# Attention scores of two heads as 64-row products in the two row groups, in five rounds a pair

## The chip, the core and the metric

The kernel runs on one core of one Trainium2 chip. The metric is the device time of one execution, in microseconds (us). TensorE (PE) multiplies, with its weight loads shown apart as PEld; VectorE (DVE), ScalarE (ACT) and GpSimd (POOL) do the rest; SyncE (SP) issues most DMAs. The matmuls write to PSUM, eight banks of 512 fp32 columns in 128 partitions. Data lies otherwise in SBUF.

## What is computed

Softmax attention whose queries are averaged in twos, then a soft mixture of experts, then a two-layer block. Only the first part is touched:

```python
def _attn_ref(q, k, v):                  # batch 4, heads 8, S = 1152, D = 64
    q_pool = q.reshape(B, H, S // 2, 2, D).mean(axis=3)          # 576 queries a head
    scores = scale * np.matmul(q_pool, k.transpose(0, 1, 3, 2))
    scores = scores - np.max(scores, axis=-1, keepdims=True)
    attn = np.exp(scores)
    attn = attn / (np.sum(attn, axis=-1, keepdims=True) + 1e-09)
    return np.matmul(attn, v)
...
x = moe(attention as 2304 x 512);  return (h - tanh(h)) @ w_out,  h = x @ w_in
```

## The kernel before

Attention goes over 16 pairs of heads (`over_pairs`: pairs 0, 1, a hardware loop over 2 to 13, then 14 and 15). The 576 queries of a head are four tiles of 128 and a rest of 64; the rests of the two heads make one mixed tile (`MIX`), so a pair has nine tiles, each of 128 queries by 1152 keys. The keys are cut in three chunks (`CHUNK`) of 512, 512 and 128.

For exactness each operand is split in a high and a low part of type fp32r. A head has 64 channels, so `kT[:, h]` holds the high part of K in one half of the partitions and the low part in the other, and `qT_hi` holds the same 64 rows twice. One matmul over 128 rows gives hi.hi + hi.lo, a second one with `qT_lo` gives lo.hi + lo.lo: two matmuls a chunk and tile, four in the mixed tile (`scores`, L345 to L357). GpSimd makes these parts for the next pair (`split_q`, `split_k`, L215 to L242).

A tile then goes like this. DVE takes the row's extreme of the chunks as they come (two reductions, L553, and a small one with the partial results, L558). ACT writes the exponential of the 1152 columns to SBUF with the row's sum (`prob`, L608). PE transposes it in nine blocks of 128 (`prob_chunk`, L371), ACT copies the first four blocks (L619) and DVE the other five (L471; L469 in the mixed tile) to `probT`, and PE multiplies `probT` by V for both heads, 64 columns each, in two column groups of one PSUM bank (`pv`, L388), in two groups of tiles a pair.

The order is a table of twelve steps a pair (`SEQ`): nine tiles, one step each to transpose the next pair's Q and K, and an empty one. Steps use two slots of three banks in turn. In step s PE transposes the tile of step s-2 and, chunk by chunk between, makes the scores of step s, while DVE and ACT work on the tile of step s-1: three tiles are under way at a time. The last block of a tile (chunk 2) has no bank until DVE has copied the middle four. The matmuls with V stand at fixed steps (`PV_STEPS`), and so do the transposes of the results (`out_chunk`, L398, L400), whose sums DVE divides by (L506 to L520).

## Time and profile before

| | us |
|---|---|
| median of 3 runs | 930.46 |
| lowest and highest | 929.25, 930.73 |
| the profiled execution, whole | 927.38 |
| its span, first to last instruction | 925.5 |
| first matmul of scores, last result of attention (start) | 14.07, 593.12 |

The page counts 859.7 us of busy PE (93% of the span), 559.0 of DVE, 474.4 of ACT and 432.6 of GpSimd. A row of groups reads: line, engine, operation, output from inputs, shapes, count, then busy time and mean ns of one, then the idle time before and who ended it. A matmul's time includes its way through the array, so that the next one starts long before it ends: the pace of matmuls is read from their starts.

### The profile page before, as it was taken

How to read it: one execution, taken by the hardware profiler on the slowest of the kernel's cores; microseconds unless marked ns; L12 is line 12 of the kernel's file. 1: busy time of each engine (PE TensorE's matmuls, PEld its weight loads, DVE VectorE, ACT ScalarE, POOL GpSimd, SP SyncE). 2: the span in 40 equal slices, each digit the busy share in tenths (PEclk: the TensorE clock that was granted, in tenths of full speed). 3: DMA queues.
4: the chain of work that ended last, by engine and by line, in shares of the span. 5: the costliest groups of instructions: out<-in, count | busy, mean ns of one | idle time of the engine just before them, and what ended most of it. 6: DMA issues, size and time to landing. Idle time of an engine off the chain costs nothing. (4 is left out here: it accounts for less than half of the span.)

```text
span 925.5 us, 16088 instructions
## 1 busy us (share of the span) xinstructions
PE 859.7 (93%) x5498; PEld 624.4 (67%) x5498; DVE 559.0 (60%) x1167; ACT 474.4 (51%) x686; POOL 432.6 (47%) x277
## 2 busy tenths in 40 slices
PE   4899999999999999999999999878769999999998
PEld 4676676776666767766766766554225888888886
DVE  4676676676676666766666766450007676666763
ACT  4455455555555555555554554321009666666662
POOL 2845746746647548449448440000008644433343
PEclk9999999999999999999999999989979999999999
DMA  5443303203203113023033043706991000000000
GB/s 133 154 112 81 80 2 80 71 8 79 51 28 79 29 50 79 10 69 79 0 79 80 1 156 144 268 6 248 395 401 46 24 24 23 23 23 23 23 18 27
DMA packets 84208, 76.53 MB, mean 83 GB/s; under 512 B 42448, under 2 KB 62928, under 8 KB 83664
## 3 DMA queue, kind: packets, MB, share of 16 engines
q1 hardware_dynamic: 81840, 75.52, 26.0%
q10 hardware_dynamic: 2336, 0.59, 0.3%
q8 instruction: 20, 0.33, 0.1%
q14 instruction: 12, 0.10, 0.0%
HBM read 71.37 MB, written 4.72 MB: 82 GB/s over the span
## 5 line engine op out<-in xcount | busy, mean ns | idle before, releaser
L608 ACT ACTIVATE prob<-ps,neg_max 128x1152 f32<-128x1152 f32 x144 | 175.4, 1218 | 74.1 <-DVE spare L558 74.1
L371 PE MATMUL ps<-ident,prob 128*128 128x128 f32 x1296 | 202.8, 284 | 10.5 <-ACT prob L608 8.0
L553 DVE TENSOR_REDUCE part_neg<-ps 128x1 f32<-128x512 f32 x288 | 186.0, 683 | 25.1 <-PE ps L355 24.8
L371 PEld LDWEIGHTS ps<-ident,prob 128*128 128x128 f32 x1296 | 144.4, 141 | 82.8 <-issue 36.6
L471 DVE COPY probT<-ps 128x512 f32<-128x512 f32 (+1 forms) x256 | 124.5, 487 | 121.5 <-PE ps L371 109.7
L355 PE MATMUL ps<-kT,qT_hi 128*128 128x512 f32 (+1 forms) x480 | 176.7, 386 | 3.8 <-issue 3.1
L619 ACT ACTIVATE probT<-ps 128x512 f32<-128x512 f32 x144 | 86.1, 598 | 159.4 <-PE ps L371 157.6
L388 PE MATMUL ps<-probT,v_nat 128*64 128x256 f32 (+1 forms) x1152 | 163.8, 415 | 1.1 <-DVE probT L469 1.0
L355 PE MATMUL ps<-kT,qT_lo 128*128 128x512 f32 (+1 forms) x480 | 159.7, 356 | 0.0
L224 POOL TENSOR_TENSOR qT_hi<-q_raw,ones 64x576 fp32r<-64x576 f32 x60 | 68.5, 1142 | 168.3 <-PE ps L355 144.2
L355 PEld LDWEIGHTS ps<-kT,qT_hi 128*128 128x128 f32 x480 | 94.4, 202 | 20.4 <-issue 10.1
L388 PEld LDWEIGHTS ps<-probT,v_nat 128*64 128x64 f32 x1152 | 73.7, 136 | 48.8 <-issue 8.7
L1073 PE MATMUL ps<-w_hi,g_even 128*128 128x512 f32 x320 | 102.8, 392 | 2.1 <-POOL g_even L1157 1.9
L355 PEld LDWEIGHTS ps<-kT,qT_lo 128*128 128x128 f32 x480 | 90.8, 192 | 10.0
L230 POOL TENSOR_TENSOR qT_lo<-q_raw,qT_hi 64x576 fp32r<-64x576 f32 x60 | 84.6, 1411 | 4.7
L1073 PE MATMUL ps<-w_hi,g_odd 128*128 128x512 f32 x256 | 81.7, 390 | 0.0
L242 POOL TENSOR_TENSOR kT<-k_raw,kT 64x1152 fp32r<-64x1152 f32 x30 | 79.4, 2648 | 2.3
L1157 POOL TENSOR_TENSOR g_even<-slot,g_even 128x1024 fp32r<-128x1024 f32 x20 | 48.2, 2410 | 58.1 <-ACT g_even L1118 58.1
L238 POOL TENSOR_TENSOR kT<-k_raw,ones 64x1152 fp32r<-64x1152 f32 x30 | 63.1, 2103 | 20.3 <-ACT k_raw L571 19.2
L1073 PEld LDWEIGHTS ps<-w_hi,g_even 128*128 128x128 f32 x320 | 60.2, 188 | 15.7 <-POOL g_even L1157 3.0
L1131 ACT ACTIVATE slot<-ps 128x1024 f32<-128x1024 f32 x36 | 37.0, 1028 | 64.7 <-PE ps L1057 64.6
L1196 DVE SCALAR_TENSOR_TENSOR slot<-slot,ps 128x1024 f32<-128x1024 f32 x36 | 44.0, 1223 | 38.7 <-ACT ps L1133 38.7
(145 smaller groups left out, 1051.5 us busy)
## 6 DMA issues: line engine op xcount, KB each, us to landing
slot<-in_moe_w SPq DMA_DIRECT2D x16, 2048.0 KB, 12.6
v_nat<-in_v SPq DMA_DIRECT2D x16, 576.0 KB, 4.8
k_nat<-in_k SPq DMA_DIRECT2D x30, 288.0 KB, 4.1
q_nat<-in_q SPq DMA_DIRECT2D x32, 256.0 KB, 4.3
out<-res SPq DMA_DIRECT2D x18, 256.0 KB, 2.0
slot<-in_moe_w_in SPq DMA_DIRECT2D x2, 2048.0 KB, 20.6
slot<-in_moe_w_out SPq DMA_DIRECT2D x8, 512.0 KB, 16.7
q_nat_r<-in_q SPq DMA_DIRECT2D x32, 64.0 KB, 3.8
```

The source lines that it names most:

```text
L224: pool.tensor_tensor(qT_hi[par][half, at], q_raw[HALF[h], Q_FROM[h]:Q_FROM[h] + SQ], ones[HALF[h], :].broadcast_to([D, SQ]), ALU.mult).the ...
L230: pool.tensor_tensor(qT_lo[par][half, at], q_raw[HALF[h], Q_FROM[h]:Q_FROM[h] + SQ], qT_hi[par][HALF[h], at].bitcast(F32), ALU.subtract).t ...
L238: pool.tensor_tensor(kT[par][HALF[h], h, :], k_raw[HALF[h], :], ones[HALF[h], :].broadcast_to([D, S]), ALU.mult).then_inc(k_high, 1)
L242: pool.tensor_tensor(kT[par][HALF[1 - h], h, :], k_raw[HALF[h], :], kT[par][HALF[h], h, :].bitcast(F32), ALU.subtract).then_inc(k_low, 1)
L355: last = nc.tensor.matmul(banks[:, c, 0:k1 - k0], stationary, kT[par][:, a, k0:k1], start=(n == 0), stop=(n == len(parts) - 1))
L371: last = nc.tensor.transpose(block_at(s, kt), src[:, kt * P:(kt + 1) * P], ident[:])
L388: last = nc.tensor.matmul(ps[64 * h:64 * h + D, VBANK, 0:n], v_nat[par][:, h, kt, :], probT[g][:, kt, h, :], start=(kt == 0), stop=(kt == ...
L471: return eng_copy(probT[g][:, k0:k1, h, col:col + P], src.rearrange("p (c q) -> p c q", c=n))
L553: nc.vector.tensor_reduce(part[:, c:c + 1], slot_banks(s)[:, c, :], AX.X, ALU.min).then_inc(part_done, 1)
L608: nc.scalar.activation(prob[prob_index(par, n)][:], slot_row(s), ACT.Exp, bias=neg_max[:, n:n + 1], scale=-1.0, accum_out=sums).then_inc(e ...
L619: evac_chunk(lambda d, s_: nc.scalar.activation(d, s_, ACT.Copy), s, j, 0).then_inc(first_evac, 1)
L1073: last = nc.tensor.matmul(ps[:, 2 * HB + i, :], a[par][:, ft * CW + i * P:ft * CW + (i + 1) * P], w(ft), start=(ft == 0 and k == 0), stop= ...
```

## The change

The queries no longer stand twice in the partitions: head 0 has partitions 0 to 63, head 1 has 64 to 127, in one `qT_hi`, one `qT_lo`, and K is `kT[:, 0]` (high) and `kT[:, 1]` (low). A chunk of scores is made for both heads at once: three products over 64 rows for each head (hi.hi, hi.lo, lo.hi; lo.lo is left out), head 0 in the upper half of the array's rows and head 1 in the lower, to banks c and 3+c. The rest of Q is laid with zeros around it, so that the mixed tile is three products over 128 rows.

The table of steps goes. A pair is five rounds (`ROUND`): two tiles in four of them, the mixed one in the third. In a round every engine has the same tiles: PE makes the scores of both, DVE their extremes, ACT their exponentials, then PE transposes head 0's (to banks 0, 1, 2, which its scores have left) and head 1's (to banks 6, 5, 4), ACT copies the first four blocks of each and DVE the others. The next round's scores may be written when those copies are done (`banks_free`). Work with V and results stands ahead of the two tiles' transposes (`visit`, `PV_AT`). DVE instead of ACT copies K for the next pair, GpSimd makes the parts with four instructions a pair over 128 partitions.

On PE, at the end of a pair, one step of before (one tile scored, one transposed):

```order
L371 MATMUL ps<-ident,prob_80 128x128 x8
L355 MATMUL ps<-kT_73,qT_hi_75 128x512
L355 MATMUL ps<-kT_73,qT_lo_77 128x512
L355 MATMUL ps<-kT_73,qT_hi_75 128x512
L355 MATMUL ps<-kT_73,qT_lo_77 128x512
L371 MATMUL ps<-ident,prob_80 128x128
L355 MATMUL ps<-kT_73,qT_hi_75 128x128
L355 MATMUL ps<-kT_73,qT_lo_77 128x128
```

and the last round of a pair of the change, on PE, where x4 and x2 are products of both heads:

```order
L254 MATMUL ps<-kT_73,qT_hi_75 128x512 x4
L254 MATMUL ps<-kT_73,qT_lo_77 128x512 x2
L254 MATMUL ps<-kT_73,qT_hi_75 128x512 x4
L254 MATMUL ps<-kT_73,qT_lo_77 128x512 x2
L254 MATMUL ps<-kT_73,qT_hi_75 128x128 x4
L254 MATMUL ps<-kT_73,qT_lo_77 128x128 x2
L296 MATMUL ps<-probT_81,v_nat_71 64x320 x8
L280 MATMUL ps<-ident,prob_79 128x128 x9
L280 MATMUL ps<-ident,prob_80 128x128 x9
```

The transposes of before belong to an older tile than the scores around them; those of the change belong to the scores above them.

On DVE, a step of before:

```order
L471 COPY probT_82<-ps 128x4x128
L553 TENSOR_REDUCE part_neg<-ps 128x1 x2
L471 COPY probT_82<-ps 128x128
L558 TENSOR_SCALAR spare,neg_max<-ps,part_neg 128x128
```

and a round of the change:

```order
L391 TENSOR_REDUCE part_neg<-ps 128x1 x2
L395 TENSOR_SCALAR spare,neg_max<-ps,part_neg 128x128
L391 TENSOR_REDUCE part_neg<-ps 128x1 x2
L395 TENSOR_SCALAR spare,neg_max<-ps,part_neg 128x128
L363 COPY probT_81<-ps 128x4x128
L363 COPY probT_81<-ps 128x128
L363 COPY probT_81<-ps 128x4x128
L363 COPY probT_81<-ps 128x128
```

The copies stood between the reductions, of an older tile; now they stand behind both tiles' reductions and are of these tiles.

The diff, cut to its core:

```diff
...
-    MIX = (None, QT)
-    TILE = [(0, 0), (1, 0), (0, 1), (1, 1), MIX, (0, 2), (1, 2), (0, 3), (1, 3)]
-    G0 = 5
-    SEQ = [('T', 0), ('T', 1), ('Q', 0), ('T', 2), ('T', 3), ('T', 4), ('K', 0), ('T', 5), ('E', 0), ('T', 6), ('T', 7), ('T', 8)]
-    PV_STEPS = [{8: (0, 6), 10: (6, 14), 12: (14, 18)}, {14: (0, 2), 15: (2, 10), 18: (10, 14), 19: (14, 18)}]
-    PV_LAST = [12, 19]
-    OUT_STEP = [14, 20]
+    ROUND = (0, 1, None, 2, 3)
+    ROUNDS = len(ROUND)
+    MIX = ROUND.index(None)
+    GN = [2 * P + QR, 2 * P]
+    PV_AT = {(3, 0): (0, 0, 0, 8), (3, 1): (0, 0, 8, 10), (4, 0): (0, 0, 10, 18),
+             (0, 0): (1, 1, 0, 10), (0, 1): (1, 1, 10, 12), (1, 0): (1, 1, 12, 18)}
+    OUT_AT = {1: 0, 3: 1}
+    PV_EVAC_AT = {0: 0, 2: 1}
...
-                for copy in range(2):
-                    sp.dma_start(q_nat_r[QR * copy:QR * copy + QR].rearrange("p h a d -> p h (a d)"), q_rest[:, bass.ds(n * 2, 2), :]).then_inc(q_in, 16)
+                sp.wait_ge(rest_zero, 1)
+                for h in range(2):
+                    sp.dma_start(q_nat_r[QR * h:QR * h + QR, h].rearrange("p a d -> p (a d)"), q_rest[:, bass.ds(n * 2 + h, 1), :].rearrange("p o e -> p (o e)")).then_inc(q_in, 16)
...
-                for k, half in enumerate(HALF):
-                    wait(pool, q_high, n * 4 - 4 + h * 2 + k)
-                    pool.tensor_tensor(qT_hi[par][half, at], q_raw[HALF[h], Q_FROM[h]:Q_FROM[h] + SQ], ones[HALF[h], :].broadcast_to([D, SQ]), ALU.mult).then_inc(q_high, 1)
-            for h in range(2):
-                wait(pool, k_high, n * 2 - 2 + h)
-                pool.tensor_tensor(kT[par][HALF[h], h, :], k_raw[HALF[h], :], ones[HALF[h], :].broadcast_to([D, S]), ALU.mult).then_inc(k_high, 1)
...
+            def split_high_low(n, par):
+                pool.wait_ge(k_copied, n)
+                wait(pool, scores_full, (n - 1) * ROUNDS * NCH)
+                pool.tensor_tensor(kT[par][:, 0, :], k_raw[:], ones[:].broadcast_to([P, S]), ALU.mult).then_inc(k_high, 1)
+                pool.wait_ge(k_high, n)
+                pool.tensor_tensor(kT[par][:, 1, :], k_raw[:], kT[par][:, 0, :].bitcast(F32), ALU.subtract).then_inc(k_low, 1)
+                pool.wait_ge(q_evac, n)
+                pool.tensor_tensor(qT_hi[par][:], q_raw[:], ones[:].broadcast_to([P, QW]), ALU.mult).then_inc(q_high, 1)
+                pool.wait_ge(q_high, n)
+                pool.tensor_tensor(qT_lo[par][:], q_raw[:], qT_hi[par][:].bitcast(F32), ALU.subtract).then_inc(q_low, 1)
...
+        def turned(h, c):
+            n = (CHUNK[c][1] - CHUNK[c][0]) * P
+            return ps[:, (c, (TBANK, 5, 4)[c])[h], 0:n]
...
-            def scores(par, j, banks, c):
-                h, t = TILE[j]
-                if h is None:
-                    parts = [(qT[par][:, QT * P + QR * a:QT * P + QR * a + P], a) for qT in (qT_hi, qT_lo) for a in range(2)]
-                else:
-                    col = h * B_TILES + t * P
-                    parts = [(qT[par][:, col:col + P], h) for qT in (qT_hi, qT_lo)]
-                k0, k1 = CHUNK[c][0] * P, CHUNK[c][1] * P
-                for n, (stationary, a) in enumerate(parts):
-                    last = nc.tensor.matmul(banks[:, c, 0:k1 - k0], stationary, kT[par][:, a, k0:k1],
-                                            start=(n == 0), stop=(n == len(parts) - 1))
-                last.then_inc(scores_full, 1)
+            def scores(p, par, r, c):
+                k0, k1 = CHUNK[c][0] * P, CHUNK[c][1] * P
+                t = ROUND[r]
+                at = slice(0, P) if t is None else slice((t + 1) * P, (t + 2) * P)
+                for n, (q, part) in enumerate(((qT_hi, 0), (qT_hi, 1), (qT_lo, 0))):
+                    if t is None:
+                        last = nc.tensor.matmul(ps[:, c, 0:k1 - k0], q[par][:, at], kT[par][:, part, k0:k1], start=(n == 0), stop=(n == 2))
+                        continue
+                    for h in range(2):
+                        last = nc.tensor.matmul(ps[:, 3 * h + c, 0:k1 - k0], q[par][HALF[h], at], kT[par][HALF[h], part, k0:k1],
+                                                start=(n == 0), stop=(n == 2))
+                last.then_inc(scores_full, 1)
+            def banks_free(p, r, c, first, last):
+                before = tiles_of(p, r)
+                if c == 0:
+                    wait(pe, first_evac, before - (0 if r == MIX + 1 else 1))
+                    if r == MIX + 1 and not last:
+                        pe.wait_ge(k_copied, p + 1)
+                elif c == 1:
+                    wait(pe, second_a, p * ROUNDS + r)
+                    wait(pe, third_evac, before)
+                elif r == MIX + 1 and not last:
+                    pe.wait_ge(q_evac, p + 1)
+                elif r != MIX:
+                    wait(pe, second_b, doubles_of(p, r))
...
-            def prob_chunk(p, par, j, s, c, out_before):
-                tau = p * TILES + j
-                if c == 0:
-                    wait(pe, exp_done, tau + 1)
-                    wait(pe, first_evac, tau)
-                    if out_before is not None:
-                        wait(pe, out_evac, out_before)
-                elif c == 2:
-                    wait(pe, second_evac, tau + 1)
-                src = prob[prob_index(par, j)]
-                for kt in range(*CHUNK[c]):
-                    last = nc.tensor.transpose(block_at(s, kt), src[:, kt * P:(kt + 1) * P], ident[:])
-                last.then_inc(ptr_full, 1)
+            def turn_prob(p, r, h):
+                tau = tiles_of(p, r) + h
+                pe.wait_ge(exp_done, tau + 1)
+                for c in range(NCH):
+                    dst = turned(h, c)
+                    for n, kt in enumerate(range(*CHUNK[c])):
+                        last = nc.tensor.transpose(dst[:, n * P:(n + 1) * P], prob[h][:, kt * P:(kt + 1) * P], ident[:])
+                    last.then_inc(ptr_full, 1)
...
-                    if tile2:
-                        _, j, back = tile2
-                        out_before = None
-                        for g in range(2):
-                            for b in range(3):
-                                so = OUT_STEP[g] - STEPS * b
-                                if s - 3 <= so < s:
-                                    out_before = (p - b) * 2 + g + 1
-                        for c in (0, 1):
-                            prob_chunk(p - back, par ^ back, j, s, c, out_before)
...
-                    if job:
-                        slot_free(pe, p, s, first, last)
-                        if job == ("T", 0, 0):
-                            if first:
-                                pe.wait_ge(first_kl, 1)
-                                pe.wait_ge(first_ql, 2)
-                                pe.wait_ge(zeroed, 8)
-                            wait(pe, k_low, p * 2)
-                            wait(pe, q_low, p * 4)
-                        fill(0)
-                        fill(1)
-                    if tile2:
-                        prob_chunk(p - back, par ^ back, j, s, 2, None)
-                    if job:
-                        fill(2)
-                    for g, b, (lo, hi) in groups_at(s, PV_STEPS, first, last):
-                        pv(p - b, par ^ b, g, lo, hi)
+            def body(p, par, first, last):
+                for r in range(ROUNDS):
+                    for c in range(NCH):
+                        banks_free(p, r, c, first, last)
+                        if r == 0 and c == 0:
+                            if first:
+                                pe.wait_ge(first_kl, 1)
+                                pe.wait_ge(first_ql, 1)
+                            wait(pe, k_low, p)
+                            wait(pe, q_low, p)
+                        scores(p, par, r, c)
+                    wait(pe, first_evac, tiles_of(p, r))
+                    if r == MIX and not last:
+                        wait(pe, second_b, doubles_of(p, r))
+                        turn_q_rest(p + 1, ps[:, TBANK - 1, BANK - P:BANK])
+                        turn_k_and_q(p + 1, q_row)
+                    if r in OUT_AT and not first:
+                        turn_out(p - 1, OUT_AT[r])
+                    visit(p, par, r, 0, first)
+                    turn_prob(p, r, 0)
+                    visit(p, par, r, 1, first)
+                    if r != MIX:
+                        if r in OUT_AT and not first:
+                            pe.wait_ge(out_evac, (p - 1) * 2 + OUT_AT[r] + 1)
+                        turn_prob(p, r, 1)
+                if last:
+                    wait(pe, first_evac, tiles_of(p, ROUNDS))
+                    turn_out(p, 0)
+                    pv(p, par, 1, 0, len(PV_ORDER))
+                    pe.wait_ge(out_evac, p * 2 + 1)
+                    turn_out(p, 1)
+            def visit(p, par, r, n, first):
+                if (r, n) in PV_AT:
+                    g, back, lo, hi = PV_AT[r, n]
+                    if not (back and first):
+                        pv(p - back, par ^ back, g, lo, hi)
...
+            def body(p, par, first, last):
+                for r in range(ROUNDS):
+                    tau = tiles_of(p, r)
+                    for h in range(heads_of(r)):
+                        maximum(p, r, h)
+                    if r == 0 and not first:
+                        invert(p - 1, par ^ 1)
+                    if r in OUT_AT and not first:
+                        result(p - 1, OUT_AT[r])
+                    if r == MIX and not last:
+                        dve.wait_ge(ktr_full, p + 2)
+                        wait(dve, k_low, p)
+                        nc.vector.tensor_copy(k_raw[:], k_row).then_inc(k_copied, 1)
+                    group_free(dve, p, r)
+                    dve.wait_ge(ptr_full, tau * NCH + 2)
+                    evac(nc.vector.tensor_copy, r, 0, 1).then_inc(second_a, 1)
+                    dve.wait_ge(ptr_full, tau * NCH + 3)
+                    evac(nc.vector.tensor_copy, r, 0, 2).then_inc(third_evac, 1)
+                    if r != MIX:
+                        dve.wait_ge(ptr_full, tau * NCH + NCH + 2)
+                        evac(nc.vector.tensor_copy, r, 1, 1).then_inc(second_b, 1)
+                        dve.wait_ge(ptr_full, tau * NCH + NCH + 3)
+                        evac(nc.vector.tensor_copy, r, 1, 2).then_inc(third_evac, 1)
...
-                    t2 = job_at(s, 2, first, last)
-                    if t2 and t2[0] == "T":
-                        _, j, back = t2
-                        pp = p - back
-                        group_read(act, pp, j)
-                        act.wait_ge(ptr_full, (pp * TILES + j) * NCH + 1)
-                        evac_chunk(lambda d, s_: nc.scalar.activation(d, s_, ACT.Copy), s, j, 0).then_inc(first_evac, 1)
-                    prev = job_at(s, 1, first, last)
-                    if prev:
-                        kind, n, back = prev
-                        t3 = job_at(s, 3, first, last)
-                        if kind != "T" and t3 and t3[0] == "T":
-                            wait(act, third_evac, (p - t3[2]) * TILES + t3[1] + 1)
-                        consume(kind, n, p - back, par ^ back, s - 1)
+            def exponential(p, par, r, h):
+                tau = tiles_of(p, r) + h
+                j = tiles_of(0, r) + h
+                act.wait_ge(neg_done, tau + 1)
+                if h == 0:
+                    wait(act, ptr_full, (tau - (0 if r == MIX + 1 else 1)) * NCH)
+                else:
+                    wait(act, ptr_full, (tau - (2 if r == MIX + 1 else 1)) * NCH)
+                if r == MIX:
+                    wait(act, mix_in, p * 32 - 32)
+                    sums = mix_sum[par][:, 0:1]
+                else:
+                    sums = row_sum[par][:, ROUND[r], h:h + 1]
+                if j == 0:
+                    wait(act, inv_done, p - 1)
+                row = flat[:, 3 * h * BANK:3 * h * BANK + S]
+                nc.scalar.activation(prob[h][:], row, ACT.Exp, bias=neg_max[:, j:j + 1], scale=-1.0, accum_out=sums).then_inc(exp_done, 1)
+            def body(p, par, first, last):
+                for r in range(ROUNDS):
+                    tau = tiles_of(p, r)
+                    if r in PV_EVAC_AT and not first:
+                        empty_v(p - 1, PV_EVAC_AT[r])
+                    for h in range(heads_of(r)):
+                        exponential(p, par, r, h)
+                    group_free(act, p, r)
+                    act.wait_ge(ptr_full, tau * NCH + 1)
+                    evac(copy, r, 0, 0).then_inc(first_evac, 1)
+                    if r == MIX:
+                        if not last:
+                            act.wait_ge(qtr_full, p + 2)
+                            act.wait_ge(k_copied, p + 1)
+                            wait(act, q_low, p)
+                            nc.scalar.activation(q_raw[:], q_row, ACT.Copy, scale=EXP_SCALE).then_inc(q_evac, 1)
+                    else:
+                        act.wait_ge(ptr_full, tau * NCH + NCH + 1)
+                        evac(copy, r, 1, 0).then_inc(first_evac, 1)
...
```

## Rows read from the trace of the kernel before

**Rows 1.** Busy time of the engines in two stretches (us, instructions), the granted clock, DMA

```profile
core 0: us, PE busy (x) PEld busy (x) DVE busy (x) ACT busy (x) POOL busy (x), PEclk, DMA share, GB/s
110.00:145.00 35.00, 33.89 (x233) 24.32 (x229) 23.50 (x59) 18.42 (x32) 20.94 (x14) 1.00 0.19 48
...
618.00:622.00 4.00, 2.33 (x13) 1.20 (x17) 3.06 (x6) 1.38 (x3) 0.00 (x0) 0.50 0.00 0
```

**Rows 2.** One line's instructions: the reciprocal on DVE, one a pair

```profile
L508 DVE RECIPROCAL row_inv<-row_den x16: 216/217/218, 55.9 to 588.0; 128x10 f32<-128x10 f32 x16
```

**Rows 3.** Timeline of PE: start us, us, what [idle before <- who ended it]

```profile
300.00 1.30 PE L388 MATMUL ps<-probT,v_nat 128*64 128x320 f32 x8
301.23 1.10 PE L371 MATMUL ps<-ident,prob 128*128 128x128 f32 x8
302.08 0.48 PE L355 MATMUL ps<-kT,qT_hi 128*128 128x512 f32 x1
302.40 0.39 PE L355 MATMUL ps<-kT,qT_lo 128*128 128x512 f32 x1
302.63 0.40 PE L355 MATMUL ps<-kT,qT_hi 128*128 128x512 f32 x1
302.86 0.39 PE L355 MATMUL ps<-kT,qT_lo 128*128 128x512 f32 x1
303.11 0.33 PE L371 MATMUL ps<-ident,prob 128*128 128x128 f32 x1
303.20 0.31 PE L355 MATMUL ps<-kT,qT_hi 128*128 128x128 f32 x1
303.34 0.27 PE L355 MATMUL ps<-kT,qT_lo 128*128 128x128 f32 x1
303.78 1.09 PE L371 MATMUL ps<-ident,prob 128*128 128x128 f32 x8 [0.17 <-ACT prob L608]
```

**Rows 4.** Timeline of DVE

```profile
302.37 0.69 DVE L471 COPY probT<-ps 128x512 f32<-128x512 f32 x1 [1.10 <-PE ps L371]
302.97 1.28 DVE L553 TENSOR_REDUCE part_neg<-ps 128x1 f32<-128x512 f32 x2
304.17 0.28 DVE L471 COPY probT<-ps 128x128 f32<-128x128 f32 x1
...
304.98 0.69 DVE L471 COPY probT<-ps 128x512 f32<-128x512 f32 x1 [0.17 <-PE ps L371]
...
311.94 1.29 DVE L553 TENSOR_REDUCE part_neg<-ps 128x1 f32<-128x512 f32 x2 [1.38 <-PE ps L355]
313.36 0.41 DVE L558 TENSOR_SCALAR_CACHE_REDUCE spare<-ps,part_neg 128x128 f32<-128x128 f32 x1
313.70 0.08 DVE L558 DVE_READ_ACCUMULATOR spare<-ps,part_neg 128x1 f32 x1
```

**Rows 5.** Timeline of ACT

```profile
302.42 1.22 ACT L608 ACTIVATE prob<-ps,neg_max 128x1152 f32<-128x1152 f32 x1
303.53 0.20 ACT L608 ACTIVATION_READ_ACCUMULATOR prob<-ps,neg_max 128x1 f32 x1
304.47 0.60 ACT L619 ACTIVATE probT<-ps 128x512 f32<-128x512 f32 x1 [0.75 <-PE ps L371]
...
313.82 1.23 ACT L608 ACTIVATE prob<-ps,neg_max 128x1152 f32<-128x1152 f32 x1 [0.19 <-DVE spare L558]
```

**Rows 6.** Timeline of PE, where scores follow products with V

```profile
309.29 1.95 PE L388 MATMUL ps<-probT,v_nat 128*64 128x256 f32 x16
311.17 0.50 PE L355 MATMUL ps<-kT,qT_hi 128*128 128x512 f32 x1
311.50 0.39 PE L355 MATMUL ps<-kT,qT_lo 128*128 128x512 f32 x1
```

**Rows 7.** Timeline of PE in the first pair

```profile
14.63 0.63 PE L355 MATMUL ps<-kT,qT_lo 128*128 128x512 f32 x1
15.06 0.63 PE L355 MATMUL ps<-kT,qT_hi 128*128 128x512 f32 x1
```

**Rows 8.** Timeline of PE and DVE at the end of attention

```profile
588.06 4.11 PE L388 MATMUL ps<-probT,v_nat 128*64 128x256 f32 x36
592.64 0.44 PE L398 MATMUL ps<-ident,outT 128*128 128x128 f32 x2 [0.47 <-ACT outT L633]
...
593.12 0.42 DVE L515 TENSOR_TENSOR x<-ps,row_inv 128x256 f32<-128x256 f32 x1 [4.23 <-PE ps L398]
```

**Rows 9.** Timeline of GpSimd: the parts of the next pair's Q and K

```profile
309.19 4.80 POOL L224 TENSOR_TENSOR qT_hi<-q_raw,ones 64x576 fp32r<-64x576 f32 x4 [12.06 <-PE ps L355]
```

398 lines of the change are left out of this document (113 added, 285 removed).

## The prediction

> **What bounds the kernel now.** I read the stretches first. In a steady stretch of attention PE is busy 33.89 of 35 us at full clock, DVE 23.50, ACT 18.42, GpSimd 20.94 [rows 1]. So PE sets the pace there. The reciprocal, once a pair, starts first at 55.9 and last at 588.0 [rows 2]: 532.1 / 15 = 35.5 us a pair, and 16 pairs are three fifths of the span. Then the timeline of PE, by its starts [rows 3]: products of scores over 512 columns start 0.23 apart (302.40, 302.63, 302.86), those over 128 columns 0.14; eight transposes take 1.09 less the last one's 0.27, so 0.11 to 0.12 each. The idle gap of 0.17 before 303.78 shows how little PE waits: while it works, DVE and ACT work on other tiles. That overlap is what the change gives up, so I also read how long each hand-over takes [rows 3 to 5].
>
> **What PE saves.** Before, a tile is four products of 0.23 and two of 0.14, 1.2 us, and the mixed one 8 x 0.23 + 4 x 0.12 = 2.3: 8 x 1.2 + 2.3 = 11.9 us a pair. After, if the two heads' products run side by side, a round is six pairs of 0.235 and three of 0.13, 1.8 us, and the mixed one 6 x 0.235 + 3 x 0.12 = 1.75: 8.95 us. That saves 2.95. No row shows row groups. The nearest are the products with V in two column groups: four such pairs of fp32 records take 1.30 us for 320 columns [rows 3], (1.30 - 0.43) / 3 = 0.29 a pair of records, twice 320 columns at 2.4 GHz for two products at once. So groups do run side by side, and I take that for rows too; the other end is one after the other (below). Changing the kind of group costs: after 16 records with V scores start 0.31 after the last one and the next 0.33 later, where 0.21 and 0.23 would do [rows 6], 0.2 in all. Some four more such changes a pair, to row groups and back, are 0.5 to 0.8. So PE's work falls by some 2.3 us a pair.
>
> The Trainium skill (TensorEngine Tiling (Array Packing), PSUM Bottleneck) says that tiling speeds up TensorE but not the emptying of PSUM, which may then be the bound. The trace has no row for it yet; DVE's 23.50 of 35 us would allow it. By PE's work alone the pair would be 33.2 us, by what the emptying allows it is the loop that follows.
>
> **What the new order costs: the loop of a round.** PE's next scores wait for copies of the transposes, which wait for the exponentials, which wait for DVE, which waits for the scores. I follow one round from the moment DVE has copied head 1's last block, us of each step:
> - PE starts the second chunk's products 0.05 later (302.37 + 0.69 = 303.06, PE 303.11). The last of three pairs starts 0.55 on (0.32 + 0.23), takes 0.39 and DVE starts 0.05 after (311.50 + 0.39 = 311.89, DVE 311.94): 1.04. The first chunk was made while the copies ran. [rows 3, 4, 6]
> - Head 0: reduction of that chunk 0.69, 0.14 until the small one (311.94 + 1.29 to 313.36), which is read out 0.42 after its start: 1.25 [rows 4]. The third chunk is there by then.
> - Head 1: two reductions 1.28, 0.14, 0.42: 1.84 [rows 4]. Nothing hides these; before, they ran beside PE's other tiles.
> - ACT starts 0.04 later (313.78, 313.82), and the exponential with its sum takes 1.31 (302.42 to 303.73): 1.35 [rows 4, 5]. Head 0's ran beside DVE.
> - PE starts the transposes 0.05 later (303.78), and DVE has the middle four at 304.98: 1.25 [rows 3, 4].
> - DVE copies them in 0.60 and the last block in 0.28: 0.88 [rows 4].
>
> Sum: 1.04 + 1.25 + 1.84 + 1.35 + 1.25 + 0.88 = 7.61 us. PE has 1.8 of scores, 2.0 of transposes and up to 2.6 of products with V in it, under 7, so it waits.
>
> The products with V stand in the wait for head 0's exponential. With the second copy's end at 0, scores are done at 1.1 and head 0's transposes are due at 0.05 + 0.99 + 1.25 + 1.35 + 0.05 = 3.7. Ten products with V of 256 columns are ten pairs of records, 2.1 and 0.3 to get back, 3.5 in all: hidden. Eight of 320 columns are 2.3: hidden, but with the results' transposes ahead (round 3) they end 0.1 late. If that cover were gone, each tenth would be paid once a round.
>
> **The mixed round and the one behind it.** The mixed tile's exponential starts as head 0's would, 4.4 after head 1's transposes began, and its transposes at 5.8 (counted from there). The next first chunk waits for ACT: 0.69 until ACT has four blocks (303.78 to 304.47), 0.60, 0.05, so it starts at 7.1. The second chunk follows at 7.9 as DVE ends (5.8 + 1.2 + 0.88), reductions can start at 8.8; then 1.25, 1.84, 1.35 and 0.05 give 13.3, and 13.4 with the late V work. K's and Q's 14 transposes (1.6 us) and DVE's copy of K (two to three times its 0.69 for 512 columns) fall into waits; if not, 13.4 becomes 14. GpSimd's four instructions of 4.80 us for Q [rows 9] become one each over twice the partitions; it has 15 us and more, and is not waited for.
>
> **The sum.** A pair is 3 x 7.61 + 13.4 = 36.2 us, against 35.5. Head: the first scores start some 0.5 later than at 14.07, since K is copied whole, and the first round runs at the low clock, 0.43 a product [rows 7]: its transposes of head 1 start at 22.0. The second pair's start at 58.8 (0.6 for the low clock), the last pair's at 58.8 + 14 x 36.2 = 565.6, its last round's at 565.6 + 28.6 = 594.2. Tail: the last group's V work, 5.46 us from its start to the last result (588.06 to 593.54 [rows 8]), now waits for the last copy, 2.25 after: the end is at 601.9, before 593.5. That is 8.4 us later. The rest of the program is as it was. From 927.4 of the profiled execution I get 935.8, and with the 3.1 by which the median of the runs lies above it, **939 us**. Each of some nine hand-overs a round may be 0.02 off, or 0.2 a round, 0.8 a pair: 13 us either way, 926 to 952.
>
> **The rivals.**
> - **PE keeps the pace** (faster). Were a double round under 7.0 us, the saved 2.3 would count: 33.2 a pair, 16 x 2.3 = 37, 893 us. For it: PE's 33.89 of 35. Against it: DVE's 3.09 and 0.88, ACT's 1.35 and PE's 1.25 in a row leave 0.4 for scores. It takes a reduction or an exponential that starts before I think it can.
> - **Weight loads of the two row groups go one after the other.** A load of 128 columns paces the transposes, 0.11 each [rows 3]; two are 0.22 a pair, as long as the products over 512 columns, but the short chunk then takes 0.66 for 0.39. With the first pair's second load 0.11 late that makes 0.11 a round and puts V work past its cover by 0.1 to 0.2: 1.0 a pair, 15 us: 954. The Trainium skill (TensorEngine Tiling (Array Packing), Key Properties) says that different tiles load and multiply in parallel; by that this rival falls, and no row here shows it for rows.
> - **The row groups don't run side by side.** Six products of 0.235 a chunk: the second chunk comes 1.1 later, V work ends 0.2 late: 1.3 a double round, 5.2 a pair, 83 us: 1020. It would be the change not doing what it says.
> - **The clock falls.** At 1.2 GHz products take 0.43, and a round some 2 us more: over 1050. The clock fell where PE was busy 2.33 of 4 us [rows 1]; here it has about 30 of 36 us in waits under 2 us.
>
> **How the numbers follow.** Chances: the loop as worked out 0.55 (939), PE's pace 0.10 (893), serial loads 0.17 (954), serial groups 0.06 (1020), the clock 0.04, something unnamed 0.08. The range must leave out the two far cases and PE's pace, which are 0.20, but some of my hand-overs may all be short: 915 to 962. 0.2% of 930.5 is 1.9 us, about what runs of this kernel can tell from no change. Faster: 0.10, 0.11 of the loop's lower end, 0.03 unnamed, 0.24. Same: 0.08. Slower: 0.68.
>
> **What would show it.** Right: on PE, idle before the transposes of `prob` put down to ACT and before the second chunk's scores put down to DVE, together over 3 us a pair, where before there is 0.17 here and there; PE's busy share near 85% in attention; DVE's reductions of head 1 straight behind head 0's with no wait; row products of a pair starting within 0.01 us; full clock. Wrong: double rounds of 7.0 us or under, or starts of the two heads' products 0.1 or more apart (loads), or 0.2 (groups), or a clock of 0.5 in attention. My forecast fails if a link of the loop is not there: if PE writes the next scores before DVE's last copy, or head 1's reductions start before head 0's end.

## The result

The changed kernel takes **941.23 us**, median of 4 runs (939.98 to 945.81), against 929.86 for the kernel before (4 runs, 928.15 to 930.73). The ratio is 1.0134, with a 95% interval of 1.0096 to 1.0171: slower by 1.3%. Its profiled execution took 941.38 us, with a span of 939.3.

Busy time and instructions over the whole span, from the page of the kernel after:

```profile
PE 835.1 (89%) x5819; PEld 597.5 (64%) x5819; DVE 589.2 (63%) x1176; ACT 456.2 (49%) x665; POOL 248.7 (26%) x154
```

The same stretch as in [rows 1], in the kernel after:

```profile
core 0: us, PE busy (x) PEld busy (x) DVE busy (x) ACT busy (x) POOL busy (x), PEclk, DMA share, GB/s
110.00:145.00 35.00, 32.50 (x251) 22.72 (x252) 24.56 (x59) 16.64 (x28) 9.21 (x6) 1.00 0.20 52
```

PE's busy share fell from 33.89 to 32.50 of 35 us and GpSimd's from 20.94 to 9.21, while DVE's rose from 23.50 to 24.56. No engine is now busy all the time. The costliest groups of attention (busy us, mean ns | idle before, and who ended most of it):

```profile
L480 ACT ACTIVATE prob<-ps,neg_max 128x1152 f32<-128x1152 f32 x144 | 175.9, 1222 | 268.8 <-DVE spare L395 268.8
L280 PE MATMUL ps<-ident,prob 128*128 128x128 f32 x1296 | 175.3, 281 | 51.0 <-ACT prob L480 49.6
L254 PE MATMUL ps<-kT,qT_hi 64*128 64x512 f32 (+1 forms) x768 | 118.0, 377 | 8.0 <-DVE qT_lo L380 2.6
```

ACT waits 268.8 us for DVE's last reduction and PE waits 51.0 us before the transposes of `prob`, nearly all of it for ACT. This is a loop through three engines, not one full engine. The reciprocal, once a pair, as in [rows 2]:

```profile
L403 DVE RECIPROCAL row_inv<-row_den x16: 216/217/219, 58.7 to 602.3; 128x10 f32<-128x10 f32 x16
```

543.6 / 15 is 36.24 us a pair where it was 35.47. The last pair, which fetches and transposes nothing for a next one, is shorter in both kernels. So below I use the mean spacing from the third reciprocal to the thirteenth, "the spacing": 35.59 before, **36.56** after. The 15 intervals between the 16 reciprocals grew by 11.5 us in sum, of the 14.0 by which the profiled executions differ.

**One double round of the loop.** PE in the kernel after (start us, us, what, idle before and who ended it), to be set beside [rows 3] and [rows 6]:

```profile
309.10 0.73 PE L254 MATMUL ps<-kT,qT_hi 64*128 64x512 f32 x4
309.66 0.40 PE L254 MATMUL ps<-kT,qT_lo 64*128 64x512 f32 x2
310.13 0.72 PE L254 MATMUL ps<-kT,qT_hi 64*128 64x512 f32 x4
310.67 0.42 PE L254 MATMUL ps<-kT,qT_lo 64*128 64x512 f32 x2
310.90 0.36 PE L254 MATMUL ps<-kT,qT_hi 64*128 64x128 f32 x4
311.07 0.30 PE L254 MATMUL ps<-kT,qT_lo 64*128 64x128 f32 x2
311.30 2.38 PE L296 MATMUL ps<-probT,v_nat 128*64 128x256 f32 x20
313.92 1.20 PE L280 MATMUL ps<-ident,prob 128*128 128x128 f32 x9 [0.24 <-ACT prob L480]
...
315.63 1.20 PE L280 MATMUL ps<-ident,prob 128*128 128x128 f32 x9
```

DVE in the same round, to be set beside [rows 4]:

```profile
309.09 0.89 DVE L363 COPY probT<-ps 128x512 f32<-128x512 f32 x2 [0.77 <-PE ps L280]
310.10 0.69 DVE L391 TENSOR_REDUCE part_neg<-ps 128x1 f32<-128x512 f32 x1
311.13 0.69 DVE L391 TENSOR_REDUCE part_neg<-ps 128x1 f32<-128x512 f32 x1 [0.34 <-PE ps L254]
311.96 0.41 DVE L395 TENSOR_SCALAR_CACHE_REDUCE spare<-ps,part_neg 128x128 f32<-128x128 f32 x1
312.30 0.08 DVE L395 DVE_READ_ACCUMULATOR spare<-ps,part_neg 128x1 f32 x1
312.30 1.28 DVE L391 TENSOR_REDUCE part_neg<-ps 128x1 f32<-128x512 f32 x2
313.72 0.41 DVE L395 TENSOR_SCALAR_CACHE_REDUCE spare<-ps,part_neg 128x128 f32<-128x128 f32 x1
...
316.76 0.89 DVE L363 COPY probT<-ps 128x512 f32<-128x512 f32 x2 [0.83 <-PE ps L280]
```

ACT's exponentials, to be set beside [rows 5]:

```profile
312.55 1.22 ACT L480 ACTIVATE prob<-ps,neg_max 128x1152 f32<-128x1152 f32 x1 [2.96 <-DVE spare L395]
314.25 1.22 ACT L480 ACTIVATE prob<-ps,neg_max 128x1152 f32<-128x1152 f32 x1 [0.39 <-DVE spare L395]
```

The reader can walk it. DVE's copies end at 309.98 (309.09 + 0.89). PE's second chunk starts at 310.13, DVE reduces it from 311.13 and takes head 0's small chunk at 311.96. It then takes head 1's two large chunks from 312.30 and its small one at 313.72, which is read out at 314.13. ACT starts head 1's exponential at 314.25, its transposes start at 315.63, and DVE's next copies run from 316.76 to 317.65. That is 7.67 us for a double round, 309.98 to 317.65.

### The profile page after: what moved, and what is told of

It is laid out like the page before. It is cut to its first block and busy times, and to the rows that moved or that the text cites. A ratio compares the mean times of both kernels' runs of the same rounds, so it can differ in the third digit from the quotient of the medians.

```text
span 939.3 us, 16591 instructions
## 1 busy us (share of the span) xinstructions
PE 835.1 (89%) x5819; PEld 597.5 (64%) x5819; DVE 589.2 (63%) x1176; ACT 456.2 (49%) x665; POOL 248.7 (26%) x154
## 5 line engine op out<-in xcount | busy, mean ns | idle before, releaser
L480 ACT ACTIVATE prob<-ps,neg_max 128x1152 f32<-128x1152 f32 x144 | 175.9, 1222 | 268.8 <-DVE spare L395 268.8
L280 PE MATMUL ps<-ident,prob 128*128 128x128 f32 x1296 | 175.3, 281 | 51.0 <-ACT prob L480 49.6
L363 DVE COPY probT<-ps 128x512 f32<-128x512 f32 (+1 forms) x256 | 113.7, 486 | 96.3 <-PE ps L280 96.3
L208 POOL TENSOR_TENSOR kT<-k_raw,ones 128x1152 fp32r<-128x1152 f32 x15 | 31.6, 2107 | 363.5 <-DVE k_raw L432 363.5
L254 PE MATMUL ps<-kT,qT_hi 64*128 64x512 f32 (+1 forms) x768 | 118.0, 377 | 8.0 <-DVE qT_lo L380 2.6
L254 PEld LDWEIGHTS ps<-kT,qT_hi 64*128 64x128 f32 x768 | 68.7, 186 | 45.7 <-issue 29.9
L254 PE MATMUL ps<-kT,qT_lo 64*128 64x512 f32 (+1 forms) x384 | 71.5, 354 | 0.0
L395 DVE TENSOR_SCALAR_CACHE_REDUCE spare<-ps,part_neg 128x128 f32<-128x128 f32 x144 | 59.0, 409 | 17.1 <-issue 0.5
L1078 DVE COPY_PREDICATED slot<-slot,ps 128x1024 f32<-128x1024 uint32 x36 | 49.3, 1368 | 21.9 <-DVE slot L1071 20.3
L948 PE MATMUL ps<-w_lo,g_even 128*128 128x512 f32 x160 | 62.5, 390 | 0.0
L948 PEld LDWEIGHTS ps<-w_hi,g_odd 128*128 128x128 f32 x256 | 48.1, 188 | 9.8
```

The lines of the kernel that those rows point to most:

```text
L254: last = nc.tensor.matmul(ps[:, 3 * h + c, 0:k1 - k0], q[par][HALF[h], at], kT[par][HALF[h], part, k0:k1], start=(n == 0), stop=(n == 2))
L280: last = nc.tensor.transpose(dst[:, n * P:(n + 1) * P], prob[h][:, kt * P:(kt + 1) * P], ident[:])
L363: return copy(probT[g][:, k0:k1, h, col:col + P], src.rearrange("p (c q) -> p c q", c=n))
L395: nc.vector.tensor_scalar(spare[:], ps[:, 3 * h + 2, 0:P], part[:, 0:1], part[:, 1:2], ALU.min, ALU.min, accum_out=neg_max[:, j:j + 1]).th ...
L480: nc.scalar.activation(prob[h][:], row, ACT.Exp, bias=neg_max[:, j:j + 1], scale=-1.0, accum_out=sums).then_inc(exp_done, 1)
L948: last = nc.tensor.matmul(ps[:, 2 * HB + i, :], a[par][:, ft * CW + i * P:ft * CW + (i + 1) * P], w(ft), start=(ft == 0 and k == 0), stop= ...
```

## The experiments

The two theories. **The loop**: copies, scores, maxima, exponential and transposes follow one another, and only what stands in that chain counts. **PE's pace**: PE's work counts as before, and something of the change made it dearer. In the table the ratio is to the kernel before in the same session (medians 928.5, 928.46, 929.39 and 928.74).

| kernel | edit | us, median | ratio (95%) | spacing |
|---|---|---|---|---|
| before | | 929.86 | | 35.59 |
| after | | 941.23 | 1.0134 (1.0096–1.0171) | 36.56 |
| e1 | after, 4 of 9 key blocks of V left out | 944.02 | 1.0160 (1.0138–1.0182) | 36.43 |
| e2 | before, the same | 882.16 | 0.9505 (0.9486–0.9524) | 32.47 |
| e3 | after, `qT_lo` products left out | 923.85 | 0.9951 (0.9928–0.9974) | 35.27 |
| e4 | after, ACT empties head 1's middle chunk | 918.63 | 0.9892 (0.9844–0.9939) | 35.06 |
| e5 | after, both heads' reductions interleaved | 941.28 | 1.0125 (1.0078–1.0173) | 36.43 |
| e6 | e5, V work moved | 925.30 | 0.9983 (0.9955–1.0011) | 35.32 |
| e7 | e4 and e6 | 916.05 | 0.9854 (0.9824–0.9883) | 34.91 |
| e8 | after, 0.4 us more on DVE a round | 973.80 | 1.0471 (1.0438–1.0504) | 38.17 |
| e9 | before, the same | 939.00 | 1.0100 (1.0070–1.0130) | 36.15 |
| e10 | e4, V work moved | 918.53 | 0.9867 (0.9831–0.9902) | 34.77 |
| e11 | e10, PE filled in one wait | 918.95 | 0.9861 (0.9825–0.9897) | 34.78 |
| e12 | e7, PE filled in one wait | 915.29 | 0.9847 (0.9821–0.9873) | 34.91 |

### Less work for PE: e1, e2

The products with V of every second block of keys are left out, so the output lacks those blocks' part. In both kernels:

```
 for kt in ...:
+    if kt % 2:
+        continue
```

> The changed kernel with 8 of the 18 products with V of each group left out (odd blocks of keys), so that its attention is not the reference's. PE has 16 pairs of records less a pair of heads, 8 x 0.267 + 8 x 0.21 = 3.8 us. Theory 'loop' (the chain scores, DVE, ACT, transposes, DVE paces a round, and PE waits in it): these products stand in waits; only round 3 ends 0.3 late in the trace, so 16 x 0.3 and 1.7 in the tail go, 7 us: about 934. Rival 'PE's work' (what PE has to do with its changes of groups paces): 16 x 3.8 = 61 us less, about 880.

> The kernel before with the same products left out. PE was busy 33.9 of 35 us there, so its work should count: both theories expect most of 61 us less, 870 to 900, less only where DVE and ACT come next. If this gains no more than the changed kernel does, PE did not set the pace before either.

Before, the spacing falls by 3.13 us, of the 3.8 us of work left out, and the time by 46 us. After, it falls by 0.13, and the time does not fall (944.02, of runs from 941.49 to 944.48, where 934 was expected). The last round of a pair on PE, in after:

```profile
303.85 2.37 PE L296 MATMUL ps<-probT,v_nat 128*64 128x320 f32 x16
306.31 1.20 PE L280 MATMUL ps<-ident,prob 128*128 128x128 f32 x9
307.96 1.20 PE L280 MATMUL ps<-ident,prob 128*128 128x128 f32 x9 [0.46 <-ACT prob L480]
```

and in e1:

```profile
303.08 1.30 PE L298 MATMUL ps<-probT,v_nat 128*64 128x320 f32 x8
305.54 1.20 PE L280 MATMUL ps<-ident,prob 128*128 128x128 f32 x9 [1.16 <-ACT prob L482]
307.19 1.20 PE L280 MATMUL ps<-ident,prob 128*128 128x128 f32 x9 [0.46 <-ACT prob L482]
```

The work left out has turned into idle time, 1.16 before 305.54 where after has none before 306.31. From the start of the products with V to the transposes it is 2.46 us in both, and 1.65 from there to the second head's. So PE set the pace before and does not set it after. The rise of e1's time lies behind attention: its last reciprocal comes 0.8 us earlier than after's (601.5, 602.3), and the rest of its span is 3.8 us longer. From there to 640 us the mean granted clock was 0.80 in e1 and 0.91 in after, whose profiled runs had 0.978 and 0.985 in all. The same work at a lower clock would be the cause, but no run shows it alone.

### More work for DVE: e8, e9

```
+    nc.vector.memset(idle[:], 0.0)      # idle: 128x512, read by nobody; head 1 only
     tensor_reduce(part_neg[:, ...], ps[:, ...], ...)
```

> The changed kernel with one more operation on DVE, a memset of 128 x 512 to a tile that nobody reads, ahead of head 1's reductions in each double round; d is what it takes, 0.3 to 0.5 us by the 0.17 of a 128 x 128 one. Theory 'loop': head 1's reductions are in the chain with no slack, so 64 x d, 19 to 32 us more: 960 to 973. Rival 'PE's work': DVE is busy 63% only and the operation is hidden, within 2 us of 941.

> The kernel before with the same memset ahead of the reductions of head 1's tiles, as many times a pair. Both theories: DVE waits for PE there and works on other tiles meanwhile, so the operation is hidden: 0 to 6 us more than 930.

The memset and what follows it, in e8:

```profile
327.30 0.48 DVE L386 MEMSET idle<- 128x512 f32 x1
327.70 1.22 DVE L394 TENSOR_REDUCE part_neg<-ps 128x1 f32<-128x512 f32 x2
```

The reduction starts 0.40 after the memset, so four memsets are 1.6 us a pair, and the spacing grows by 1.61: all of it shows, as in a loop. The profiled executions differ by 34.2 us. The 15 intervals between the reciprocals hold 24.9 of them, 3.8 come before the first reciprocal (58.7, 62.5) and 5.5 behind the last (602.3, 631.1). The first pair has its own memsets, and the stretch from 18 to 40 us ran at a mean granted clock of 0.69 in e8, against 0.92 after:

```profile
18.00:40.00 22.00, 15.63 (x79) 12.97 (x80) 12.89 (x30) 8.73 (x14) 1.68 (x2) 0.69 0.05 20
```

Behind attention the clock was lower too, 0.84 from 628 to 660 us in e8 and 0.99 from 600 to 632 in after. What it cost there is not worked out.

e9 was a miss: I expected 0 to 6 us and measured 10.5. The spacing grows by 0.56 of 1.6, so DVE had less slack before than its 23.50 of 35 us suggests. In e9 a copy of transposes stands behind the reductions, and PE waits for it:

```profile
304.68 0.33 PE L372 MATMUL ps<-ident,prob 128*128 128x128 f32 x1 [0.24 <-DVE probT L472]
```

PE's idle time put down to DVE rose from 0.2 to 3.4 us between 100 and 560 us, some 0.25 a pair. That is under half of the 0.56, and where the rest comes from stays open. A third of an added time showed before and all of it after.

### Less in the chain: e3, e4

e3 leaves the low part of Q out of the scores (`n` in 0, 1 instead of 0, 1, 2), 3.0 us of PE a pair, of which only the second chunk's last product of each round stands in the loop.

> The changed kernel without the products of the low part of Q (two of the three products a chunk remain), so that its scores are less exact. PE has 0.235 + 0.235 + 0.13 = 0.6 us less in each of five rounds, 3.0 a pair. Theory 'loop': only the second chunk's last product is in the chain, 0.235 in each of the five rounds, 1.2 a pair, 19 us: 922. Rival 'PE's work': 3.0 a pair, 48 us: 893.

The spacing falls by 1.29 and the time to 923.85. That is the size the loop gives, not the one that PE's pace gives. e4 moves one copy: ACT, not DVE, empties head 1's middle four blocks.

```
-    dve.wait_ge(ptr_full, tau * NCH + NCH + 2)
-    evac(nc.vector.tensor_copy, r, 1, 1).then_inc(second_b, 1)
+    act.wait_ge(ptr_full, tau * NCH + NCH + 2)
+    evac(copy, r, 1, 1).then_inc(second_b, 1)
```

> ACT instead of DVE copies the middle four blocks of head 1, so that this part of the change is undone: DVE can copy the last block, for which PE's second chunk waits, 0.6 sooner. Theory 'loop': the wait goes, as far as PE has the first chunk to do: 0.24 in the three double rounds that wait so, 0.42 in the mixed one, 1.14 a pair, 18 us: 923. Rival 'PE's work': 0, 941. A third possibility, ACT's two copies in a row keep the third chunk's bank too long: within 0.24 of the gain, so 923 to 941.

The first sentence of this expectation is wrong: the copy is not a part of the change. Before, DVE copied the middle four blocks of every tile too (L471 and L469, 144 copies, as the 144 of L363 and L361 after). What went from ACT to DVE is K's copy, once a pair (327.84, 1.36 us), and DVE still waits for PE behind it:

```profile
330.38 0.89 DVE L361 COPY probT<-ps 128x512 f32<-128x512 f32 x2 [1.19 <-PE ps L280]
```

So e4 is a further change and not the change less one part. It measured 918.63, better than I expected: the spacing fell by 1.50, where 1.14 was worked out. ACT and DVE now empty side by side, in e4:

```profile
303.90 1.09 ACT L451 ACTIVATE probT<-ps 128x512 f32<-128x512 f32 x2 [0.27 <-PE ps L280]
304.44 0.29 DVE L363 COPY probT<-ps 128x128 f32<-128x128 f32 x1 [0.94 <-PE ps L280]
```

And PE's second chunk no longer waits for the copies. It starts 0.80 after the first one's start (332.86 - 332.06) instead of 1.03 (310.13 - 309.10):

```profile
332.06 0.73 PE L254 MATMUL ps<-kT,qT_hi 64*128 64x512 f32 x4
332.63 0.40 PE L254 MATMUL ps<-kT,qT_lo 64*128 64x512 f32 x2
332.86 0.62 PE L254 MATMUL ps<-kT,qT_hi 64*128 64x512 f32 x4
```

The second chunk's products also take 0.70 from there to the third chunk's (333.56), instead of 0.77 (310.13 to 310.90). These are 0.3 a double round together, more than the 0.24 that I had put.

So **the change with this one copy given to ACT is faster than the kernel before** (0.9892, interval 0.9844 to 0.9939). On DVE the copy stood among other tiles' work before the change; after it, it stands in the chain of its own round, and that place alone makes the difference between a loss of 1.3% and a gain of 1.1%.

### The order of the reductions, and the V work: e5, e6

e5 reduces in the order head 0 first chunk, head 1 first, head 0 second, head 0 small, head 1 second, head 1 small, so that head 1's first chunk uses DVE's wait for PE (0.34 at 311.13). In short, for the double rounds, with the waits left out:

```
-    for h in range(heads_of(r)):
-        maximum(p, r, h)
+    reduction(0, 0); reduction(1, 0)
+    reduction(0, 1); total(0)
+    reduction(1, 1); total(1)
```

> DVE reduces the first chunk of head 1 while it waits for the second chunk of head 0 (order 0-first, 1-first, 0-second, 0's small one, 1-second, 1's small one), all else as in the change. Theory 'loop': head 1's exponential starts 0.43 sooner and head 0's 0.17 later. In rounds 1 and 4 the 0.43 is won; in rounds 0 and 3 two products with V stand between the two heads' transposes, which are 1.7 apart already, so nothing is won in round 3 and 0.17 lost in round 0: 0.7 a pair, 11 us, 930. Rival 'PE's work': 0, 941.

A miss, 941.28: no gain. On DVE it worked, head 1's small reduction coming at 313.29, 1.16 behind head 0's at 312.13, where 1.76 lay between them in after (311.96, 313.72). The rows of ACT in e5 tell why it brought nothing:

```profile
312.72 1.22 ACT L508 ACTIVATE prob<-ps,neg_max 128x1152 f32<-128x1152 f32 x1 [3.13 <-DVE spare L411]
313.84 0.19 ACT L508 ACTIVATION_READ_ACCUMULATOR prob<-ps,neg_max 128x1 f32 x1
313.93 1.21 ACT L508 ACTIVATE prob<-ps,neg_max 128x1152 f32<-128x1152 f32 x1
```

Head 0's exponential starts 0.17 later, counted from the copies' end (309.98 in both), since head 1's first reduction now stands before its own second one. Head 1's can't start until ACT is free, 1.21 behind, and so comes 0.32 earlier than after's 314.25, not the 0.43 by which DVE was earlier (313.29 for 313.72). What is left of that is lost on PE, in e5:

```profile
314.09 1.20 PE L280 MATMUL ps<-ident,prob 128*128 128x128 f32 x9 [0.40 <-ACT prob L508]
315.22 0.65 PE L296 MATMUL ps<-probT,v_nat 128*64 128x256 f32 x4
315.80 1.20 PE L280 MATMUL ps<-ident,prob 128*128 128x128 f32 x9
```

Head 1's exponential and its read-out are over at 315.24 (315.04 + 0.20), but four records with V stand ahead of its transposes, which start at 315.80, 0.17 later than after's. Two links behind the one that was shortened took its gain in this round: ACT a little of it, and V work that had been hidden the rest. e6 puts these products where PE waits anyway:

```
-PV_AT = {(3, 0): (0, 0, 0, 8), (3, 1): (0, 0, 8, 10), (4, 0): (0, 0, 10, 18),
-         (0, 0): (1, 1, 0, 10), (0, 1): (1, 1, 10, 12), (1, 0): (1, 1, 12, 18)}
+PV_AT = {(3, 0): (0, 0, 0, 9), (4, 0): (0, 0, 9, 18),
+         (0, 0): (1, 1, 0, 10), (1, 0): (1, 1, 10, 18)}
```

> As the run before, and the products with V that stood between the two heads' transposes moved ahead of both (10 and 8 of the one group in rounds 0 and 1, 9 and 9 of the other in rounds 3 and 4). Theory 'loop': 0.43 in rounds 0, 1 and 3 and 0.35 in round 4, 1.64 a pair, 26 us less than the change: 915. Rival 'PE's work': 941, since PE does the same. If only 0.7 a pair comes, the two products between were not what held rounds 0 and 3.

The spacing falls by 1.24 against after, of 1.64 that I expected, and the time to 925.3 instead of 915. The direction is right and the size is not; why 0.4 a pair is missing was not looked into. The runs went from 923.57 to 931.38, which spacings don't explain (below).

### What is best, and the clock: e7, e10, e11, e12

e7 is e4 and e6 together, e10 is e4 with the V work moved and without interleaving.

> As the run before, with DVE's interleaved order of reductions too. Theory 'loop with ACT in a row': where the order was interleaved the two exponentials stood back to back, 1.21 apart, so head 1's can't start sooner than that after head 0's; here no wait is left before head 0's second reduction, and head 1's first one puts head 0's exponential off by 0.5, as much as the spacing falls (1.70 to 1.21). So 0 to 0.1 a round either way: 913 to 916. Rival: interleaving is worth the same 0.1 to 0.3 a round as without ACT's copy, 10 us less: 905.

> ACT copies head 1's middle blocks, and no products with V stand between the two heads' transposes (10 and 8, 9 and 9); DVE's order is the change's. Theory 'loop': head 1's transposes of round 3, which start 0.26 after their exponential is there, start at once; in the other rounds the products between cost nothing. 0.26 a pair, 4 us less than the 918.6 with ACT's copy alone: 914.5, and so about 1.5% less than the kernel before.

e7 measured 916.05. e10's spacing, 34.77, is 0.29 below e4's, as expected, yet its median is e4's. Its six runs went from 914.1 to 920.63, and those with the longer times had the lower mean clock: 914.1, 916.01 and 916.57 at 0.983, 920.48 at 0.978 and 920.63 (the profiled one) at 0.977. In the profiled one the clock fell in the last pair's mixed round, which has no transposes of K and Q (windows of e10, columns as above):

```profile
554.00:560.00 6.00, 3.53 (x17) 2.93 (x18) 2.26 (x6) 1.91 (x3) 0.00 (x0) 0.71 0.01 0
560.00:566.00 6.00, 6.00 (x37) 3.56 (x33) 3.76 (x9) 2.31 (x3) 0.00 (x0) 0.72 0.00 0
```

and PE had been idle there for 2.47 us:

```profile
556.97 2.15 PE L280 MATMUL ps<-ident,prob 128*128 128x128 f32 x9 [2.47 <-ACT prob L478]
```

In the same place PE was idle as long in after:

```profile
584.87 1.18 PE L280 MATMUL ps<-ident,prob 128*128 128x128 f32 x9 [2.46 <-ACT prob L480]
```

and in e4:

```profile
560.65 1.17 PE L280 MATMUL ps<-ident,prob 128*128 128x128 f32 x9 [2.47 <-ACT prob L478]
```

Nine transposes take 2.15 us in e10 and 1.2 in the two others, where the clock stayed at 1.00. So an idle stretch of this length doesn't bring the low clock each time. e11 and e12 fill that wait with 14 transposes that nobody reads:

```
+    if r == MIX and last:
+        wait(pe, second_b, doubles_of(p, r))
+        for m in range(14):
+            nc.tensor.transpose(k_row[:, m % 9 * P:(m % 9 + 1) * P], ident[:], ident[:])
```

> ACT copies head 1's middle blocks, products with V moved, and in the last pair, where the mixed round has no K and Q to transpose and PE idles 2.47 us with a clock of 0.5 from 557 to 564 us in the trace, 14 transposes of the identity fill the wait; nobody reads them. Theory 'clock' (in the run without them the low clock behind that idle time ate the expected 4 us): no low clock at 557 to 564, 3 us less than 918.5: 915 to 916. Rival (moving the products gained nothing, the low clock is no matter): 918 to 919, and if the clock falls all the same, idle time there is not what brings it.

> The same with the interleaved reductions. Its trace without the filling had a low clock only at 21 to 24 us within attention, so by 'clock' the filling gives nothing here: 914 to 917. If it gives 3 us as well, the filling works in another way than by the clock.

In e11's profiled execution the place ran at full clock:

```profile
558.00:564.00 6.00, 5.04 (x44) 3.85 (x44) 2.80 (x8) 1.91 (x3) 0.00 (x0) 1.00 0.01 0
```

but its first pair, which has no V work, did not:

```profile
21.00:35.00 14.00, 11.26 (x53) 9.62 (x51) 5.78 (x14) 6.81 (x12) 0.00 (x0) 0.51 0.00 0
```

and the median stayed at 918.95 (912.7 to 921.3, the widest range of all: 921.02 at a mean clock of 0.974, 912.7 at 0.983). e12's 915.29 lies within e7's runs. So in one profile the place kept its clock with the filling, as it did without any in e4 and after. Neither that the filling keeps the clock nor that it gains time is shown. One profile of each kernel doesn't say how often which place loses its clock, and that stays open.

**The best version** by the median is e12 or e7, 1.5% faster than the kernel before. Their intervals overlap with those of e4, e10 and e11, so the runs don't tell these five apart. e4, with one instruction moved, has most of the gain.

## Why the prediction was right, and where it was short

The forecast was 939 (915 to 962), slower, and the likeliest case was the loop. Measured 941.23. By its steps:

- **What bounds the kernel before**: right. e2 gains 3.13 us a pair from 3.8 less PE work. The overlap of DVE with PE was not free, though: a third of what e9 added to DVE shows.
- **PE's saving**: the direction is right, the size of 2.3 a pair is not measured by itself. The second chunk's six records take 0.77 us (310.13 to 310.90) for two heads, where the two products of one head took 0.46 before and those of two 0.92. An estimate from the starts: scores of a double round are 0.80 (e4, where nothing holds them), 0.77 and 0.40 (310.90 to 311.30), 1.97 us. Two tiles were 2 x (1.03 + 0.28) = 2.6 before (302.08 to 303.11, and two products of 0.14). That is 0.65 less, 2.6 in four double rounds. It turned into waits, as forecast: 51.0 us of idle before the transposes, 3.2 a pair. Two of the signs were not met: PE's busy share is 93% (32.50 of 35) and not 85%, and some records of a pair start up to 33 ns apart and not within 10. The step from column groups to row groups was weak: the 0.29 of a pair of records would also fit two products of 320 columns one after the other. The starts after the change settle it for rows.
- **The loop of 7.61**: 7.67 in the rows above. By its links: 1.15 from the copies' end to the reduction (forecast 1.04; PE answered after 0.15, not 0.05); 1.17 for head 0's (1.25, because the read-out at 312.30 lies beside the next reduction, not ahead of it); 1.83 for head 1's with its read-out (1.84); 1.50 to the transposes, for 1.35 and 0.05 (ACT started 0.12 after DVE, not 0.04, and PE 0.07 after ACT); 1.13 (1.25 with a hand-over of 0.05 in it) and 0.89 (0.88). Hand-overs were 0.2 longer in sum and the overlap gave most of it back.
- **Mixed round and the next**: 13.4 forecast. Between the last small reductions of rounds (321.40, 327.27, 335.01), the steady rows give 5.87 and 7.74, 13.61. V work was late in round 3: PE's transposes start at 335.27 after ACT's end at 335.10, and at 337.09 after 336.77. With a usual hand-over of 0.07 the second one is 0.25 late, where 0.1 was put; e10, which moves that V work, has a spacing 0.29 below e4's. K's transposes and copy did fall into waits.
- **A pair**: 36.56 for 36.2, the 0.06 of each double round and the 0.2 of the mixed one and the next. That is the term that was too small: 0.36 x 14 = 5.0 us, and the rows show 4.9 (transposes of `prob` of head 1 in the second pair's first double round start at 59.92, in the last pair's last one at 600.20: 540.3 later, forecast 535.4).
- **The first pair**: forecast 58.8, measured 59.92. The clock fell once more than I had, for 3.4 us in the first pair's mixed round, to a mean of 0.55 (1.2 GHz in most of it), where before ran at 1.00 (window of after):

```profile
31.00:34.40 3.40, 3.40 (x14) 2.81 (x12) 1.58 (x3) 0.60 (x1) 0.00 (x0) 0.55 0.02 5
```

- **The tail**: forecast 7.7 from the last transposes to the last result, measured 7.82. To be set beside [rows 8]:

```profile
600.20 1.20 PE L280 MATMUL ps<-ident,prob 128*128 128x128 f32 x9 [0.52 <-ACT prob L480]
602.40 4.11 PE L296 MATMUL ps<-probT,v_nat 128*64 128x256 f32 x36
607.09 0.41 PE L304 MATMUL ps<-ident,outT 128*128 128x128 f32 x2 [0.57 <-ACT outT L453]
607.60 0.42 DVE L412 TENSOR_TENSOR x<-ps,row_inv 128x256 f32<-128x256 f32 x1 [4.41 <-PE ps L304]
```

The last result is at 608.0, 14.5 after before's 593.5, where I had 8.4. Of the sum's own error of 5.6 us (941.4 for 935.8), 4.9 is the pairs, 1.1 the first pair, 0.1 the tail, and the rest of the program took 0.5 less. That the median came within 2.2 us of the forecast is partly luck: the 3.1 us by which before's median lay above its profiled run did not come back in after, whose profiled run is at its median.

**The rivals.** PE's pace fell with e1. Serial weight loads and serial row groups both fell with the rows: the second chunk's three pairs of products take 0.77 us with both loads of each pair in it, and the records of the two heads start within 3 to 33 ns of each other (309.094 and 309.098, 310.128 and 310.131, 310.433 and 310.466), their loads likewise (309.093 and 309.096). The Trainium skill (TensorEngine Tiling (Array Packing), Key Properties), by which different tiles load and multiply in parallel, is borne out here for two row groups of 64. The low clock took 3.4 us of one pair in the profiled run, not the whole of attention.

**What was not tested.** No run has the row groups in the old table of steps, or the new rounds with products over all rows. So that the new order and not the row groups costs the time is argued from the rows of the loop and from the runs that take work off PE and off DVE; the gain of the row groups alone has no run.

## What to carry to other kernels

When an engine that sets the pace is relieved by doing two independent pieces at once, ask which overlap the two pieces gave each other: here one tile's scores had covered another's reductions and exponential, and with both heads at once what PE saved became waits. Write the new chain as one round, link by link; then mainly cuts in the chain count. Work that had been harmless on an engine may stand in the new chain: head 1's middle chunk stayed on DVE, as before, and given to ACT, which waits, it turned the loss into a gain (e4). The hand-overs in the round above took 0.07 (ACT to PE), 0.12 (DVE to ACT) and 0.15 (DVE to PE). Test a claimed bound by taking work away from it (e1 against e2), since the busy share, 93% after, doesn't tell.

## What the runs showed of the hardware

- Both row groups run their products side by side (the rows show the operands as f32): a pair over 512 columns follows the one before by 0.23 us (310.67, 310.90), what one product over all rows took before. Two pairs over 128 columns take 0.17 together (310.90 to 311.07), and the third chunk in all 0.40 until the V work starts (311.30), where I had put 3 x 0.13; the change of kind of group is in it.
- An idle stretch of PE of 2.5 us was followed by the low clock in one place and not in another: in after PE was idle for 2.48 us before 28.65, and the clock was low (1.2 GHz) from some 31 us on; it was idle for 2.46 us before 584.87, and the clock stayed at 2.4 GHz. In after's pairs from the second to the last it was never low. e11's runs, of one and the same program, went from 912.7 to 921.3 us, the two shortest at a mean clock of 0.983 and 0.987 and the two longest at 0.974.
